# The short chunk first instead of last, in a fused attention and two-MLP kernel

### What does this kernel compute?

```python
def mab(q, kv):                       # attention
    s = scale * (q @ kv.transpose(0, 2, 1))
    s = s - s.max(-1, keepdims=True)
    a = np.exp(s)
    a /= a.sum(-1, keepdims=True) + 1e-09
    return a @ kv
h = mab(I, x)                         # 32 inducing points look at all tokens
x = mab(x, h)                         # each token looks at the 32 results
x = np.maximum(0.01 * (x @ w_in), x @ w_in) @ w_out        # first MLP
h2 = x @ moe2_w_in
return (h2 / (1 + np.exp(-1.702 * h2))) @ moe2_w_out       # second MLP
```

### What does the change do?

Chunk 0 now has 48 tokens of each quarter (192 columns) and the other 24 have 128, so the tokens of chunk c begin at `start(c)`. Score groups begin with chunk 2 at token 176, six in place of seven: five of 512 and one of 384. Their steps move accordingly. The fourth piece of G, and ScalarE's copy of it, come ahead of chunk 0's turning and copy. The helper functions of the first two chunks work on `span(c)` rows.

```diff
+    SHORT = QTOK - (CHUNKS - 1) * SPAN
...
-    TAIL = 64
-    GROUPS2 = [(g * 4 * SPAN, WINDOW) for g in range(LAST)] + [(QTOK - TAIL, TAIL)]
+    FIRST2 = SHORT + SPAN
+    GROUPS2 = [(t, min(WINDOW, QTOK - t)) for t in range(FIRST2, QTOK, 4 * SPAN)]
+    STAGE2 = len(GROUPS2)
...
-    S2_AT = ((0, 9),) + tuple((4 * g - 2, 9) for g in range(1, GROUPS))
-    SCORES_AT = ((0, 10),) + tuple((4 * g - 2, 10) for g in range(1, GROUPS))
-    EXP_AT = ((0, 13),) + tuple((4 * g - 2, 14) for g in range(1, GROUPS))
-    NORM_AT = ((1, 2),) + tuple((4 * g - 1, 2) for g in range(1, GROUPS))
+    S2_AT = ((0, 13),) + tuple((4 * g, 9) for g in range(1, STAGE2))
+    SCORES_AT = ((0, 14),) + tuple((4 * g, 10) for g in range(1, STAGE2))
+    EXP_AT = ((1, 1),) + tuple((4 * g, 14) for g in range(1, STAGE2))
+    NORM_AT = tuple((4 * g + 1, 2) for g in range(STAGE2))
...
         def span(c):
-            return min(SPAN, QTOK - c * SPAN)
+            return SHORT if c == 0 else SPAN
+
+        def start(c):
+            return 0 if c == 0 else SHORT + (c - 1) * SPAN
...
-                    g = c // 4
-                    first = c * SPAN - GROUPS2[g][0]
+                    g = (c - 2) // 4
+                    first = start(c) - GROUPS2[g][0]
...
             g_piece(2)
+            g_piece(3)
             turn_first(0)
-            g_piece(3)
...
-            for j in range(3):
+            for j in range(PIECES):
                 g_hi_piece(j)
             copy_first(0)
-            g_hi_piece(3)
...
-                        dve.wait_ge(stack_loaded[1], 256 * stacks_before(4 * g - 1))
+                        dve.wait_ge(stack_loaded[1], 256 * stacks_before(4 * g + 1))
```

More of the change, by code:

```diff
@@ L41, in attention_moe_kernel @@
     WINDOW = 512
-    TAIL = 64
-    GROUPS2 = [(g * 4 * SPAN, WINDOW) for g in range(LAST)] + [(QTOK - TAIL, TAIL)]
-    assert (CHUNKS - 1) // 4 == LAST and 4 * SPAN <= WINDOW and (CHUNKS - 1) * SPAN >= QTOK - TAIL
+    FIRST2 = SHORT + SPAN
+    GROUPS2 = [(t, min(WINDOW, QTOK - t)) for t in range(FIRST2, QTOK, 4 * SPAN)]
+    STAGE2 = len(GROUPS2)
+    assert 4 * SPAN <= WINDOW and all(n % SQUARE == 0 for _, n in GROUPS2)
     LAG_OUT1, LAG_IN2, LAG_OUT2 = 3, 5, 8
@@ L83, in attention_moe_kernel @@
         early.close()
-        e_late = sb("e_late", [128, GROUPS - 2, WINDOW], fp32)
+        e_late = sb("e_late", [128, STAGE2 - 2, WINDOW], fp32)
         e_hi = sb("e_hi", [128, WINDOW], fp32r)
@@ L140, in attention_moe_kernel @@
         mass0 = sb("mass0", [SPAN, 3, QUARTERS], fp32)
-        peak2 = sb("peak2", [128, GROUPS, WINDOW // SQUARE], fp32)
+        peak2 = sb("peak2", [128, STAGE2, WINDOW // SQUARE], fp32)
         mass2 = sb("mass2", [128, 3, WINDOW // SQUARE], fp32)
@@ L228, in out_parts @@
         def out_parts(c):
-            return (c * SPAN + span(c) - 1) // BLOCK - c * SPAN // BLOCK + 1
+            return (start(c) + span(c) - 1) // BLOCK - start(c) // BLOCK + 1
         def exists(chunk):
@@ L275, in _ @@
                     for part in range(out_parts(t)):
-                        b = t * SPAN // BLOCK + part
-                        begin, end = max(t * SPAN, b * BLOCK), min(t * SPAN + span(t), (b + 1) * BLOCK)
+                        b = start(t) // BLOCK + part
+                        begin, end = max(start(t), b * BLOCK), min(start(t) + span(t), (b + 1) * BLOCK)
                         sp.dma_start(out_chunks[b, :, :].rearrange("c (q n) -> c q n", q=QUARTERS)[:, :, begin - b * BLOCK:end - b * BLOCK],
-                                     out[:, :, begin - t * SPAN:end - t * SPAN]).then_inc(out_stored[t % 2], 16)
+                                     out[:, :, begin - start(t):end - start(t)]).then_inc(out_stored[t % 2], 16)
                 c = i + 1
                 if c >= 2 and exists(c):
-                    g = c // 4
-                    first = c * SPAN - GROUPS2[g][0]
+                    g = (c - 2) // 4
+                    first = start(c) - GROUPS2[g][0]
                     sp.wait_ge(stack_turned, 2 * (g + 1))
@@ L433, in first_scores @@
                 for q in range(QUARTERS):
-                    last = nc.tensor.matmul(ps[0:SPAN, FIRST_BANK[c], q * M:(q + 1) * M],
-                                            x_t_q[:, q, c * SPAN:(c + 1) * SPAN], h_t[:, 0:M], start=True, stop=True)
+                    last = nc.tensor.matmul(ps[0:span(c), FIRST_BANK[c], q * M:(q + 1) * M],
+                                            x_t_q[:, q, start(c):start(c) + span(c)], h_t[:, 0:M], start=True, stop=True)
                 last.then_inc(first_ready, 1)
@@ L440, in turn_first @@
                 for q in range(QUARTERS):
-                    last = nc.tensor.transpose(ps[:, TURN_BANK[c], q * SPAN:(q + 1) * SPAN],
-                                               pack[:, q, :, :].rearrange("p s m -> p (s m)"), ident[0:SPAN, 0:SPAN])
+                    last = nc.tensor.transpose(ps[:, TURN_BANK[c], q * span(c):(q + 1) * span(c)],
+                                               pack[0:span(c), q, :, :].rearrange("p s m -> p (s m)"),
+                                               ident[0:span(c), 0:span(c)])
                 last.then_inc(first_turned, 1)
@@ L490, in iteration @@
                         turn_first(1)
-                    for g in range(GROUPS):
+                    for g in range(STAGE2):
                         if S2_AT[g] == (i, p):
@@ L586, in exp_first @@
                 act.wait_ge(first_steps, 8 * c + 2)
-                nc.scalar.activation(e0[:, :], e0[:, :], ACT.Exp, scale=SCALE).then_inc(first_exp, 1)
+                e = e0[0:span(c), :]
+                nc.scalar.activation(e, e, ACT.Exp, scale=SCALE).then_inc(first_exp, 1)
             def copy_first(c):
@@ L710, in g_piece, with by_quarter @@
                                                in1=ps[:, G_BANK[j], :], op0=ALU.mult, op1=ALU.add).then_inc(g_split, 1)
[L712 to L716, removed]
+            def by_quarter(v, c):
+                return v.rearrange("p (q o) -> p q o", o=1).broadcast_to([span(c), QUARTERS, M])
@@ L718, in shift_first, with rows @@
+            def rows(v, c):
+                return v[0:span(c), :].rearrange("p (q m) -> p q m", m=M)
             def shift_first(c):
-                done = 8 * c
+                done, n = 8 * c, span(c)
                 dve.wait_ge(first_ready, c + 1)
-                scores = ps[0:SPAN, FIRST_BANK[c], 0:128].rearrange("p (q m) -> p q m", m=M)
-                nc.vector.reduce_max(peak0[:, :], scores, AX.X).then_inc(first_steps, 1)
+                scores = ps[0:n, FIRST_BANK[c], 0:128].rearrange("p (q m) -> p q m", m=M)
+                nc.vector.reduce_max(peak0[0:n, :], scores, AX.X).then_inc(first_steps, 1)
@@ L723, in shift_first @@
                 dve.wait_ge(first_steps, done + 1)
-                nc.vector.tensor_tensor(e0_q, scores, by_quarter(peak0[:, :]), ALU.subtract).then_inc(first_steps, 1)
+                nc.vector.tensor_tensor(rows(e0, c), scores, by_quarter(peak0[0:n, :], c), ALU.subtract).then_inc(first_steps, 1)
             def weigh_first(c):
-                done = 8 * c
+                done, n = 8 * c, span(c)
                 dve.wait_ge(first_exp, c + 1)
-                nc.vector.reduce_sum(mass0[:, 0, :], e0_q, AX.X).then_inc(first_steps, 1)
+                nc.vector.reduce_sum(mass0[0:n, 0, :], rows(e0, c), AX.X).then_inc(first_steps, 1)
@@ L730, in weigh_first @@
                 dve.wait_ge(first_steps, done + 3)
-                nc.vector.tensor_scalar_add(mass0[:, 1, :], mass0[:, 0, :], EPS).then_inc(first_steps, 1)
+                nc.vector.tensor_scalar_add(mass0[0:n, 1, :], mass0[0:n, 0, :], EPS).then_inc(first_steps, 1)
                 dve.wait_ge(first_steps, done + 4)
-                nc.vector.reciprocal(mass0[:, 2, :], mass0[:, 1, :]).then_inc(first_steps, 1)
+                nc.vector.reciprocal(mass0[0:n, 2, :], mass0[0:n, 1, :]).then_inc(first_steps, 1)
@@ L734, in weigh_first @@
                 dve.wait_ge(first_steps, done + 5)
-                nc.vector.tensor_tensor(a0[:, :].rearrange("p (q m) -> p q m", m=M), e0_q, by_quarter(mass0[:, 2, :]),
-                                        ALU.mult).then_inc(first_steps, 1)
+                nc.vector.tensor_tensor(rows(a0, c), rows(e0, c), by_quarter(mass0[0:n, 2, :], c), ALU.mult).then_inc(first_steps, 1)
             def pack_first(c):
-                done = 8 * c
+                done, n = 8 * c, span(c)
+                twice = a0[0:n, :].rearrange("p (q o m) -> p q o m", o=1, m=M).broadcast_to([n, QUARTERS, 2, M])
@@ L742, in pack_first @@
                     dve.wait_ge(first_turned, 1)
-                nc.vector.tensor_copy(pack[:, :, 0:2, :].bitcast(fp32r), a0_twice).then_inc(first_steps, 1)
+                nc.vector.tensor_copy(pack[0:n, :, 0:2, :].bitcast(fp32r), twice).then_inc(first_steps, 1)
                 dve.wait_ge(first_steps, done + 7)
```

(2 more changed lines are left out.)

### What does the profiler show before the change?

The page is one execution under the profiler, slowest core; times in us unless marked ns, Lnnn a source line. Parts: engine busy times, 40 slices in busy tenths (PEclk is TensorE's granted clock), DMA queues, the critical chain, the costliest instruction groups (busy, mean ns, idle before and its releaser), DMA issues.

```text
span 951.7 us, 12424 instructions
## 1 busy us (share of the span) xinstructions
PE 942.2 (99%) x4502; PEld 767.2 (81%) x4502; DVE 744.3 (78%) x1368; ACT 680.1 (71%) x1315; POOL 24.7 (3%) x43
## 2 busy tenths in 40 slices
PE   8999999999999999999999999999999999999998
PEld 6667788888788888878888878888878888888887
DVE  3679789777879777779778779877788877778774
ACT  4587686777687776777767777767768777768676
POOL 6400000000000000000000000000000000000000
PEclk9999999999999999999999999999999999999999
DMA  9200000000000000000000010010000000100000
GB/s 361 88 1 12 17 8 23 12 11 23 11 12 21 3 23 22 2 23 16 8 23 17 6 23 13 10 23 13 11 23 1 22 23 1 23 20 4 16 12 16
DMA packets 48060, 23.66 MB, mean 25 GB/s; under 512 B 32640, under 2 KB 47488, under 8 KB 47488
## 3 DMA queue, kind: packets, MB, share of 16 engines
q1 hardware_dynamic: 47568, 22.38, 8.4%
q10 hardware_dynamic: 432, 0.51, 0.2%
HBM read 10.60 MB, written 6.39 MB: 18 GB/s over the span
## 4 chain that ended last, share of the span: by engine, by line
PE 96%; ACT 2%; DVE 1%; DMA 0%; issue 0%; DVEq 0%; ACTq 0%
PE ps L506 10%; PE ps L526 9%; PE ps L509 9%; PE ps L507 9%; PE ps L527 9%; PE ps L530 9%; PE ps L467 9%; PE ps L465 9%; PE ps L464 9%; PE ps L484 9%; PE ps L344 1%; ACT leaky L612 1%; PE ps L428 1%; ACT relu_hi L611 1%; PE ps L354 1%; PE ps L375 1%
## 5 line engine op out<-in xcount | busy, mean ns | idle before, releaser
L632 ACT ACTIVATE gelu<-ps 128x512 f32<-128x512 f32 (+1 forms) x400 | 236.2, 591 | 241.0 <-PE ps L530 239.4
L814 DVE TENSOR_TENSOR gelu_lo<-gelu,gelu_hi 128x512 fp32r<-128x512 f32 (+1 forms) x400 | 270.6, 677 | 151.0 <-ACT gelu_hi L633 150.7
L803 DVE TENSOR_TENSOR relu_lo<-leaky,relu_hi 128x512 fp32r<-128x512 f32 (+1 forms) x400 | 271.4, 679 | 19.1 <-ACT leaky L612 6.0
L633 ACT ACTIVATE gelu_hi<-ps 128x512 fp32r<-128x512 f32 (+1 forms) x400 | 234.4, 586 | 0.0
L614 ACT ACTIVATE leaky<-ps 128x512 f32<-128x512 f32 (+1 forms) x379 | 226.8, 598 | 0.0
L801 DVE CAST relu_hi<-leaky 128x512 fp32r<-128x512 f32 (+1 forms) x379 | 155.2, 409 | 10.5 <-ACT leaky L614 10.5
L467 PE MATMUL ps<-relu_lo,w_out_hi 128*128 128x512 f32 (+1 forms) x400 | 155.2, 388 | 1.5 <-DVE relu_lo L803 1.5
L506 PE MATMUL ps<-gelu_hi,w_out_lo 128*128 128x512 f32 (+1 forms) x400 | 155.1, 388 | 0.0
L526 PE MATMUL ps<-y_hi,w_in_lo 128*128 128x512 f32 (+1 forms) x400 | 154.4, 386 | 0.5 <-ACT gelu_hi L633 0.5
L509 PE MATMUL ps<-gelu_lo,w_out_hi 128*128 128x512 f32 (+1 forms) x400 | 154.0, 385 | 0.0
L465 PE MATMUL ps<-relu_hi,w_out_hi 128*128 128x512 f32 (+1 forms) x400 | 153.9, 385 | 0.0
(11 more groups left out here) (112 smaller groups left out, 595.9 us busy)
## 6 DMA issues: line engine op xcount, KB each, us to landing
x_t<-x_transposed SPq DMA_DIRECT2D x5, 960.0 KB, 14.2
a_stack<-hi_t SPq DMA_DIRECT2D x176, 16.0 KB, 1.8
a_stack<-lo_t SPq DMA_DIRECT2D x176, 16.0 KB, 1.8
w_out_sb<-w_out SPq DMA_DIRECT2D x2, 1024.0 KB, 12.6
w_in_sb<-w_in SPq DMA_DIRECT2D x2, 1024.0 KB, 13.7
out_chunks<-out_sb SPq DMA_DIRECT2D x3, 240.0 KB, 2.7
out_chunks<-out_sb SPq DMA_DIRECT2D x3, 224.0 KB, 2.7
out_chunks<-out_sb SPq DMA_DIRECT2D x3, 208.0 KB, 2.7
```

The costliest lines, as they stand in the source:

```text
L803: nc.vector.tensor_tensor(relu_lo[:, p % DEPTH, 0:w], leaky[:, p % DEPTH, 0:w], relu_hi[:, p % DEPTH, 0:w].bitcast(fp32), ALU.subtract).th ...
L814: nc.vector.tensor_tensor(gelu_lo[:, f % DEPTH, 0:w], gelu[:, f % DEPTH, 0:w], gelu_hi[:, f % DEPTH, 0:w].bitcast(fp32), ALU.subtract).the ...
```

### What were the times without the change?

| what | value |
|---|---|
| median of 3 runs | 954.2 us (953.92 to 955.69) |
| profiled execution, its time | 953.78 us |
| profiled execution, its span | 951.7 us |
| TensorE (PE) busy | 942.2 us, 99% |
| VectorE (DVE) busy | 744.3 us, 78% |
| ScalarE (ACT) busy | 680.1 us, 71% |
| share of the chain that ended last | PE 96%, ACT 2%, DVE 1% |

### Faster or slower?

Change in run time: +0.66%.

The changed kernel took 960.9 us (median of 6 runs, 959.75 to 961.77) against 953.9 us before on the same chip: ratio 1.0066, 95% interval 1.0056 to 1.0076. It is slower by 7 us, where 953.5 us was predicted. The profiled executions stand at 957.9 us of span after and 951.7 us before.

The account below looks back on a forecast made before the run. TensorE was taken to bound the kernel from about 72 us, ScalarE mainly before; 0.55 us less score work, a first Prelu 0.5 us earlier and a 0.4 us longer end made minus 0.7 us: 953.5 us, range 951.0 to 956.2.

Parts of the forecast that it names:

- what the narrow first chunk shortens and what it moves: Start of kernel: ramp much shorter, but the wide work it skipped moves into the TensorE-bound part; 7.4 us lost again.
- the matmul work it saves: TensorE-bound part: about 0.55 us of score work disappears, estimated from the full group's 0.99 us.
- TensorE never idles from about 72 us on: From about 72 us to the end: TensorE bounds the kernel, issuing a matmul every 0.225 us in a steady stretch.
- The way to the slow side that was named: Iteration 0: short steps expose chunk 1's chain latency and the three-tile lag, 15 us not 12.3, total 956.2; slower given 0.18.
- iteration 0: First part of the ramp: 12.3 us, with narrow chunk 0 work and the unchanged rest showing as stalls.
- The ramp: Stretch before TensorE sets the pace: 19.4 us after the change, 26.7 us before.
- The first Prelu: Start of the ramp: comes some 0.5 us earlier, as G's fourth piece no longer stands before it.
- the first five tiles of iteration 1: Second part of the ramp: tiles stay wide, with y, exponential and the table load, about 7.1 us.
- TensorE would lose about as much in this ramp as before: Ramp: TensorE needs 12.0 of 19.4 us, so 7.4 us are lost, against roughly 7.3 us before.
- A wider last copy and store: End of the kernel: the last copy and store are wider, plus 0.4 us.

### Why was the prediction wrong?

**The main cause.** The copies that carry chunk 2's softmax weights into place have a length of their own that does not shrink with the chunk: sixteen issues by one queue at 0.63 us each, of which the last starts 9.5 us after the first, and 1.8 us from there until it lands: 11.3 us from the end of the turning (71.35) to the first use (82.66). What they hide behind is the rest of chunk 1's iteration. When they begin, chunk 2's first matmul is about five steps away in both kernels. Before, a step had ten wide matmuls and took 2.27 us, so it was 11.7 us away (80.96 to 92.64), and the copies just fitted, with 0.1 to 0.2 us between the last landing and the loading of the weights. With the short chunk first, six of the ten matmuls in those steps belong to chunk 0 and are narrow; a step takes 1.60 us, five are 8 us, and TensorE stood still for 3.4 us. With GpSimd issuing half of the sixteen copies beside SyncE, the wait was gone and the kernel took 956.4 us, at a ratio of 1.0012 to the kernel before, in place of 960.9 us and 1.0066. And in the kernel before, normalising score group 0 one step later, which takes away the margin and changes nothing else in the program, brought a wait of 1.7 us at the same place and a ratio of 1.0026.

The Trainium skill, "DMA: Bandwidth & Descriptors", section "Issuing engines are not separate DMA queues", says that starting DMAs from several engines saves only the sequencers' time to start them, usually small beside the DMA itself. The first half agrees with the run on two queues: a copy still took 1.6 to 1.9 us to land, and what shrank was the row of issues. The second does not hold for this row: the fifteen issues ahead of the last took 9.5 of the 11.3 us, the last landing 1.8.

**The clock.** The 3.4 us wait was followed by 3.4 us with the granted clock at 0.50 of full speed, and two steps were longer by 1.7 us together. Wait and clock make 5.1 us, set against 6.2 us between the two profiled spans. With the copies from two queues the clock stayed full at that place; with the high part's copies started early and a wait of 2.2 us it fell and cost 1.7 us again; with a wait of 1.7 us in the kernel before it stayed full. That the wait brings the fall is what these four profiled executions suggest; why it fell after one wait and not after another they do not show.

**The step that failed.** The prediction listed what the narrow first chunk shortens and what it moves, found that they cancel, and left the score groups' path out of the sum but for the matmul work it saves. It held that TensorE never idles from about 72 us on, and so took chunk 2's weights to be on time, as they were before, without asking by how much. That wait, which the sum put at nothing, measured 3.4 us, and the lower clock behind it another 1.7. The trace of before had the answer: last copy issued at 90.5 with 1.8 us to land, weights loaded at 92.4. It even had a case of the path running late: at 166.5 us a weight load of a later chunk stood 0.16 us until its last copy had landed. That TensorE shows no wait in a profile does not say that there is slack.

**The way to the slow side that was named** was a first iteration of 15 us from exposed latencies. It did not happen: iteration 0 took 11.2 us from its first matmul to the first one of iteration 1 (43.66 to 54.89), and the time came from a wait that the prediction had not named.

**The ramp was right as a sum, its parts by luck.** The ramp is the stretch before TensorE sets the pace, from ScalarE's first Prelu pass to the first tile whose high part VectorE makes; 19.4 us were forecast and 63.24 - 44.05 = 19.2 us measured. Of this, 12.3 us were put down to iteration 0 and 7.1 to the first five tiles of iteration 1; from Prelu to Prelu it was 55.34 - 44.05 = 11.3 and 63.24 - 55.34 = 7.9 us, two misses of 1.0 and 0.8 us that cancel. The first Prelu came 0.7 us earlier (44.05 against 44.84 on the chain, 44.74 in the timeline) where 0.5 was forecast: the copy of the fourth piece of G no longer follows chunk 0's, and h was ready 0.1 us earlier in this execution. That TensorE would lose about as much in this ramp as before fits the sum of the spans: wait 3.4, clock 1.7 and end 1.6 make 6.7 us, the spans differ by 6.2, and 0.5 us of gain is left for ramp and score work together.

**The end was mis-sized.** A wider last copy and store were put at 0.4 us; from the last matmul's start to the end of the span it took 1.6 us more (5.0 instead of 3.3). The copy is 0.33 us of it, and the last chunk of 128 tokens reaches over two output blocks, so two stores are issued in a row, 1.22 us in place of 0.53; the rest is split between the wide last matmul and the landing, and was not taken apart by a run. With the wait removed this end is the likely reason that the kernel still stood behind the one before: the shortest span with two queues, 952.6 us, is 0.9 above the profiled 951.7 of the kernel before and 1.2 above its shortest, 951.4, and 1.6 us lost at the end less 0.5 to 0.7 gained earlier comes to about that. This last sum was argued, not isolated.

### What carries over to other kernels?

When work in a pipelined stage gets shorter, go through everything that runs beside it with a length of its own (a row of DMA issues, a table load, a chain through several engines) and compare each with the new length of the stage, beginning with those that end closest to their use; the absence of a wait before the change says nothing of the margin. A row of small DMAs from one queue costs its issues, so count them times the issue time, and try giving half to a queue that is idle, which paid here. A store that the end of the kernel waits for should be the shortest there is: moving the short chunk away from the end cost more than its copy's width.

### What did the runs show of the hardware that was not expected?

- SyncE's DMA instruction for a copy of 16 KB took 0.59 us (0.63 from start to start), and single ones took longer: 1.35 us in the run that started the high part's copies early, up to 1.77 us later in the kernel before. GpSimd's eight took 4.58 us, 0.57 each on average.
- The granted clock fell to 0.50 after waits of 3.4 and 2.2 us, but not after one of 1.7 us, and cost 1.7 us both times. In one execution it was also at 0.50 from 48.5 to 55 us, with TensorE shown busy for 6.46 of those 6.5 us and no wait of it above 0.5 us from 38 us on; the iteration that this stretch lies in became 1.3 us longer. Why it fell there stays open.
- The first part, up to h, took 38.2 to 38.5 us in three profiled executions and 40.2 to 40.4 in two, on the same program text there. In those two the five large loads of x took a median of 15.9 and 16.3 us to land, in the other three 14.2 to 14.7; nothing here shows why. A gain of 1 us can be hidden by it, and is better read from a trace against its own start than from totals.
